# Quartered scores, alternate loads and ScalarE-issued decay sums in an attention, MLP and expert kernel

## The diff under test

Each score product, 40 rows by 128 columns of weights, becomes two of 64 columns each, so that the four of a pair lie on four quarters of the array. The three DMAs of the decay sums move from SyncE to ScalarE, which issues them after its step 1. Output gates 3, 4 and 5 are loaded in steps 7, 9 and 11 instead of 6, 8 and 10, and MLP pieces 2, 3 and 4 in steps 6, 8 and 10 (before, pieces 2, 3, 4 and 5 in steps 6, 7, 9 and 10).

```diff
@@ SyncE
             load_values(4)
-            sp.wait_ge(cum_clear, 1)
-            sp.wait_ge(late_parts, 1)
-            for part in range(3):
-                sp.dma_start(cum3[32 * part:32 * part + 2 * H, EARLY:NC], l_parts[:, part]).then_inc(late_cum_in, 16)
             load_output_gates(2)
             load_mlp_piece(1)
             piece = 2
             for n in range(5, STEPS):
                 load_queries(n)
                 load_values(n)
+                if n % 2 == 1 and n > 5:
+                    load_output_gates(n // 2)
                 if n % 2 == 0:
-                    load_output_gates(n // 2)
-                if n > 5 and n % 3 != 2:
                     load_mlp_piece(piece)
                     piece += 1
             load_mlp_piece(piece)
@@ TensorE, scores
                 for j in range(PAIRS):
-                    for g in range(2):
-                        rows = slice(ODD * g, ODD * g + D)
-                        last = nc.tensor.matmul(ps_s[g][:, j * P:(j + 1) * P], qk_s[rows, s, 1, j, :], qk_s[rows, s, 0, j, :],
-                                                start=True, stop=True)
+                    for c in range(2):
+                        for g in range(2):
+                            rows, to = slice(ODD * g, ODD * g + D), slice(ODD * c, ODD * (c + 1))
+                            last = nc.tensor.matmul(ps_s[g][to, j * P:(j + 1) * P], qk_s[rows, s, 1, j, to], qk_s[rows, s, 0, j, :],
+                                                    start=True, stop=True, skip_group_check=True)
                 last.then_inc(scores_ready, 1)
@@ ScalarE
+            def late_sums():
+
+                act.wait_ge(cum_clear, 1)
+                act.wait_ge(late_parts, 1)
+                for part in range(3):
+                    act.dma_start(cum3[32 * part:32 * part + 2 * H, EARLY:NC], l_parts[:, part]).then_inc(late_cum_in, 16)
+
@@ ScalarE, step(n)
                 output_gates(n)
+                if n == 1:
+                    late_sums()
```

## What the kernel has to compute

```python
# q, k, v, o_gate: (2, 8, 768, 40); i_gate, f_gate: (2, 8, 768)
for t in range(S):
    m_new = np.maximum(f_gate[:, :, t] + m, i_gate[:, :, t])
    f_stab = np.exp(f_gate[:, :, t] + m - m_new)
    i_stab = np.exp(i_gate[:, :, t] - m_new)
    m = m_new
    C = f_stab[..., None, None] * C + i_stab[..., None, None] * np.einsum('bhd,bhe->bhde', vt, kt)
    n = f_stab[..., None] * n + i_stab[..., None] * kt
    h_tilde = np.einsum('bhde,bhe->bhd', C, qt)
    denom = np.maximum(np.abs(np.einsum('bhd,bhd->bh', n, qt)[:, :, None]), 1.0)
    y[:, :, t] = sigmoid(o_gate[:, :, t]) * h_tilde / denom
x = y as (1536, 320)
x = (x @ w_a) * (x @ w_b) @ w_out            # inner width 1536
p = domain_probs / domain_probs.sum(-1)
out = sum(p[:, e:e+1] * (np.maximum(x @ w1[e], 0) @ w2[e]) for e in range(4))   # inner width 1024
```

## Baseline

| | |
|---|---|
| median of 3 runs | 601.79 us (599.25 to 602.24) |
| profiled execution, time | 600.08 us |
| profiled execution, span | 598.0 us |
| PE busy | 589.8 us (99%) |
| DVE, ACT, POOL busy | 207.3, 156.2, 198.8 us |
| chain that ended last | PE 95%, DVE 2%, DMA 1%, issue 1% |
| of it by line: L706, L873, L771 | 46%, 28%, 11% |
| of it by line: L522 (scores), L571, DMA cum<-l_parts | 2%, 2%, 1% |

### Profiler output for the unedited kernel

The page is one execution under the profiler, slowest core; times in us unless marked ns, Lnnn a source line. Parts: engine busy times, 40 slices in busy tenths (PEclk is TensorE's granted clock), DMA queues, the critical chain, the costliest instruction groups (busy, mean ns, idle before and its releaser), DMA issues.

```text
span 598.0 us, 14619 instructions
## 1 busy us (share of the span) xinstructions
PE 589.8 (99%) x6339; PEld 545.3 (91%) x6339; DVE 207.3 (35%) x392; ACT 156.2 (26%) x356; POOL 198.8 (33%) x200
## 2 busy tenths in 40 slices
PE   8999999999999999999999999999999999999997
PEld 5787788888999999989999999999999999999996
DVE  8676544255313422242313132322313231313232
ACT  6887531223212322132111111211111211111120
POOL 7878899984000000038500068200285000000000
PEclk9999999999999999999999999999999999999999
DMA  7986323231000000003200013100031000001011
GB/s 203 275 242 163 98 81 94 70 102 58 1 1 2 1 1 1 1 19 98 81 1 2 1 54 107 36 1 2 12 103 47 1 1 2 2 1 46 1 45 45
DMA packets 19932, 31.46 MB, mean 53 GB/s; under 512 B 3456, under 2 KB 12736, under 8 KB 19872
## 3 DMA queue, kind: packets, MB, share of 16 engines
q1 hardware_dynamic: 19840, 30.51, 17.7%
q10 hardware_dynamic: 32, 0.05, 0.0%
HBM read 28.43 MB, written 1.97 MB: 51 GB/s over the span
## 4 chain that ended last, share of the span: by engine, by line
PE 95%; DVE 2%; DMA 1%; issue 1%; ACT 0%; SPq 0%; DVEq 0%; POOL 0%; ACTq 0%; POOLq 0%
PE bank L706 46%; PE bank L873 28%; PE bank L771 11%; PE bank L522 2%; PE bank L571 2%; PE bank L679 1%; PE bank L510 1%; PE bank L601 1%; DMA cum<-l_parts 1%; PE bank L555 1%; PE bank L651 1%; PE bank L493 1%; PE bank L541 0%; DMA g_f<-gates 0%; PE bank L587 0%
## 5 line engine op out<-in xcount | busy, mean ns | idle before, releaser
L706 PE MATMUL bank<-xx,wab 64*128 64x512 f32 x1740 | 221.3, 387 | 0.0
L706 PEld LDWEIGHTS bank<-xx,wab 64*128 64x128 f32 x1740 | 186.4, 184 | 13.6 <-issue 0.2
L348 POOL TENSOR_TENSOR wab<-raw,zeros 128x768 fp32r<-128x768 f32 (+2 forms) x32 | 40.4, 1262 | 186.0 <-PE bank L771 121.7
L706 PE MATMUL bank<-xx,ex 64*128 64x512 f32 x720 | 89.5, 388 | 0.0
L706 PEld LDWEIGHTS bank<-xx,ex 64*128 64x128 f32 x720 | 73.6, 184 | 5.7 <-ACT prod L1030 0.2
L1323 DVE SCALAR_TENSOR_TENSOR more<-bank,more 128x512 fp32r<-128x512 f32 x48 | 30.9, 686 | 111.7 <-ACT more L1086 111.7
L771 PE MATMUL bank<-act_h,wout 64*128 64x512 f32 x360 | 69.3, 386 | 0.0
L1086 ACT ACTIVATE act_h<-bank 128x512 fp32r<-128x512 f32 x48 | 26.1, 597 | 153.5 <-PE bank L706 153.5
L1256 DVE TENSOR_TENSOR prod<-prod,bank 128x512 f32<-128x512 f32 x36 | 24.7, 687 | 107.7 <-ACT prod L1030 107.1
L1323 DVE SCALAR_TENSOR_TENSOR act_l<-bank,act_h 128x512 fp32r<-128x512 f32 x48 | 30.9, 686 | 75.2 <-ACT act_h L1086 75.2
L1086 ACT ACTIVATE more<-bank 128x512 fp32r<-128x512 f32 x48 | 26.1, 596 | 118.0 <-PE bank L706 115.6
(11 more groups left out here) (130 smaller groups left out, 653.3 us busy)
## 6 DMA issues: line engine op xcount, KB each, us to landing
raw<-w SPq DMA_DIRECT2D x16, 320.0 KB, 3.0
raw<-w SPq DMA_DIRECT2D x16, 256.0 KB, 2.6
nat_s<-nat SPq DMA_DIRECT2D x12, 324.0 KB, 8.1
qk_s<-qk SPq DMA_DIRECT2D x24, 160.0 KB
raw<-w SPq DMA_DIRECT2D x16, 128.0 KB, 2.6
tok<-o_gate SPq DMA_DIRECT2D x6, 320.0 KB, 8.1
raw<-w_out SPq DMA_DIRECT2D x6, 320.0 KB, 3.8
raw<-w_a SPq DMA_DIRECT2D x4, 384.0 KB, 4.7
```

The lines of the kernel that those rows point to most:

```text
L348: nc.gpsimd.tensor_tensor(hi, src, zero, ALU.add).then_inc(piece_hi, 1)
L706: return nc.tensor.matmul(psums[m][:, :], w[m][n][HALVES[r]], x[lo][k][HALVES[r]], start=start, stop=stop, skip_group_check=True)
```

## Measured

New time over old: 1.0069, so slower.

The changed kernel took 604.57 us (median of 10 runs, 603.05 to 606.08) against 600.05 us of the kernel before measured beside it (598.54 to 603.8): a ratio of 1.0069, 95% interval 1.0051 to 1.0088. It is slower by 4.5 us, outside the predicted range. The profiled execution took 603.05 us, its span is 601.1 us (598.0 before).

A forecast was written before the change was run, and what follows sets the result against it. TensorE was taken to bound the kernel almost everywhere; scores about nothing, decay sums minus 0.4 us and loads hidden gave minus 0.4 us with uncertain sign, so 601.2 us, range 598.9 to 603.8.

The forecast's parts named there:

- Decay sums: TensorE's 0.72 us wait for them: issued by ScalarE, they land sooner than 5.31 us after issue, taking 0.4 us back.
- Scores: Attention steps' score groups: 32 instructions take 1.0 to 1.16 us, between plus 0.9 and minus 1.0 us in all, about nothing.
- Loads: Weight piece 3 and later come a step or so later; a delay of one or two us stays hidden.
- The way to the other side: In the scores, loading 64 weight columns into each quarter sets the pace, 1.35 us a step: plus 3 us, kernel 604.5 us.

## Afterwards

### Why the prediction was wrong

The forecast was 601.2 us, a gain of 0.4 us with an uncertain sign; the kernel became 4.5 us slower (604.57 against 600.05 us).

The main cause is the move of the decay sums to ScalarE, and in it the wait that SyncE lost. SyncE had waited for the sums to be made, issued them, and only then sent 704 KB of output gates and weights. Without the wait, these loads went out at 15.2 and 15.8 us, ahead of the sums at 17.6 to 18.9 us, and the sums landed at 26.8 instead of 23.9 us. TensorE stood still for 4.04 instead of 0.72 us, and behind that wait it ran at half clock (1.2 GHz) for some 6.8 us. The kernel before with this move alone took 606.48 us against 600.12 us. With the loads held until ScalarE had issued the sums, the sums landed in 3.1 us (median) on the same queue and the wait was gone; with the loads let go some 4 us earlier, and the sums issued within 0.4 us of the same times, the landing took 6.9 us (median). This shows that the loads and not the queue delayed them.

- Decay sums: the forecast had them land sooner than the 5.31 us of before and took 0.4 us back, since ScalarE's "own queue has no loads ahead of it". This is the step that failed, in sign and in size. A queue of its own is no place ahead of the loads: issued behind two large loads of another queue, the last sum took 7.89 us to land, not less than the 5.31 us of before. The Trainium skill says on its page "DMA: Bandwidth & Descriptors", section "Issuing engines are not separate DMA queues", that transfers issued by different engines run on the same 16 DMA engines and interleave. The runs agree: 7.9 us for the last sum with SyncE's loads ahead, 3.4 us at most with them behind. The forecast looked at the DMAs that moved and not at what the removed wait had held back.
- The clock was not in the forecast at all. Filling the wait with constant products, which left the landing nearly as late as it was (7.5 us for the last sum), kept the clock full and brought the kernel from 604.57 to 601.27 us, that is from 4.5 to 1.5 us above the kernel before measured beside it. Half clock behind an idle stretch was thus worth about 3 us, nearly as much as the 3.3 us by which the wait itself grew.
- Scores: the forecast was about nothing, 1.0 to 1.16 us a group, that is between 0.08 us less and 0.07 us more than before. The groups measured 0.87 us against 1.09 us, a saving of 0.22 us each and some 1.8 us in the eight groups behind the wait. The 1.9 us between the kernel with only the sums moved (606.48 us) and the changed one (604.57 us) fits it, though the intervals of the two overlap. The products from the carried memory, 16 in 0.58 us, were the wrong measure: 32 score instructions took 1.5 times that, not twice. Alone, the quartered scores gained nothing that can be measured (599.5 us): in the profiled execution a gap of 1.46 us in the middle of one score group took most of it back. That gap ended 2.85 us after a packet of 16 KB had started on the instruction queue, as did three like it in other kernels (2.75 to 2.91 us); in the changed kernel, which has no such gap, the packet starts at 31.03 us, some 6 us before TensorE comes to that place.
- Loads: forecast as hidden, and by themselves they were. The alternate order alone took 599.97 us.
- The way to the other side that the forecast named, slow weight loads into the quarters, did not happen. That its 604.5 us is nearly the measured 604.57 us is chance.
- The sums of the forecast are slightly off: 0.4 us less than the 601.79 us of before is 601.4, not 601.2 us, 3 us more is 604.8, not 604.5 us, and 12 groups by 0.07 us are 0.8, not 0.9 us. None of it matters for the outcome.

What stays open: with the sums put back on SyncE and the rest of the change kept, the kernel took 602.9 us, 3 us more than before, though neither the scores nor the loads cost anything alone. Its profiled execution, 600.19 us, has a gap of 1.19 us in a score group and 3.4 us of half clock behind it, with a mean granted clock of 0.997. The other three, 602.76 to 603.08 us, list 0.993. By an estimate from these means they spent about 8 us at half clock, and half of the 5 us more is about the time by which they are longer. So the loss there is again the clock; why it falls in every execution of that kernel, and in hardly any with the quartered scores alone, is not shown.

### What to carry to other kernels

A wait in an engine that issues loads also holds back everything behind it. Before a small, urgent DMA is moved to another queue, look at which large loads the old place had kept behind it, and keep them behind it. Where TensorE would stand idle for some us in a kernel that it bounds, reckon the wait twice, once as idle time and once as half clock behind it, or fill it with harmless products. Waits of 4.04, 4.17 and 4.50 us came with 6.8 to 10.2 us of half clock here. Shorter gaps went either way: those of 1.19 and 2.56 us were followed by 3.4 us of half clock, that of 1.46 us by none.

### What the runs showed of the hardware

- Score products on four quarters of the array, 32 instructions with 64 weight columns each, took 0.87 us, against 1.09 us for 16 instructions with 128 columns on two halves.
- In three kernels (the quartered scores alone, the sums back on SyncE, SyncE held until the sums were issued) TensorE stopped at the same place of the program, after 17 of the 32 score instructions of step 5, for 1.46, 1.19 and 2.56 us, for nothing that the profile names. The kernel before has such a gap of 0.69 us elsewhere, in the scores at 51.7 us. All four gaps ended 2.75 to 2.91 us after one packet of 16 KB had started on the instruction queue, while the loads took from 79.5% upwards of the DMA engines' time. The kernels with quartered scores have 52 such packets, those with halves 50. That TensorE waited for its instructions fits all of this, but it was not tested, and neither was whether the loads made them late.
